# A head's value product in one burst, earlier hash sums, and key preparation moved to ScalarE and Pool

## The diff under test

`attend` does nothing in five of the six slots and all six chunks in slot 4. The hash sums move from slot 3 to slot 2. The keys of the next head are scaled in place and then rounded by ScalarE in slot 0, behind that slot's exponentials; before, Pool did this in one instruction. Their remainder moves from VectorE to Pool, in slot 1, where Pool made the remainder of the queries before; that one moves to slot 0. The queries are rounded in slot 5, for the head after the next.

```diff
-    HASH = 3
+    HASH, AT_ONCE = 2, TILES - 2
...
-        def round_keys(pair, h, n, free):
-            pool.wait_ge(k_loaded[n], 16 * pair + 16)
-            if not free:
-                pool.wait_ge(scores_ready, TILES * h - TILES)
-            gate(3)
-            nc.gpsimd.tensor_scalar(k_main[n][:, :], k_raw[n][:, :], SCALE, 1.0,
-                                    ALU.mult, ALU.mult).then_inc(k_high, 1)
...
+        def cut_keys(h, n, done):
+
+            if done is not None:
+                pool.wait_ge(normalised, done)
+                gate(3)
+            pool.wait_ge(k_high, h + 1)
+            nc.gpsimd.tensor_tensor(k_mask[n][D:P, :], k_raw[n][D:P, :], k_main[n][D:P, :].bitcast(F32),
+                                    ALU.subtract).then_inc(k_low, 1)
+            pool.wait_ge(k_low, h + 1)
+            gate(3)
...
                 if i == 0 and more:
-                    round_keys(pair + n, h + 1, 1 - n, begun == 0 and n == 0)
+                    cut_queries(h + 1, 1 - n)
                 if i == 1 and more:
-                    cut_queries(h + 1, 1 - n)
+                    cut_keys(h + 1, 1 - n, SLOTS * pair + (s - LAG_NORM) if begun or n else None)
...
+        def round_keys(pair, h, n):
+            act.wait_ge(k_loaded[n], 16 * pair + 16)
+            nc.scalar.activation(k_raw[n][:, :], k_raw[n][:, :], ACT.Copy, scale=SCALE).then_inc(k_scaled, 1)
+            act.wait_ge(k_scaled, h)
+            high_of(k_main[n][:, :], k_raw[n][:, :]).then_inc(k_high, 1)
...
                 exponentials(pair, s, bringing)
+                if i == TILES - 1 and not last:
+                    round_queries(pair + 1, n)
                 if i == 0 and not (last and n == 1):
-                    round_queries(pair + n, 1 - n)
+                    round_keys(pair + n, 2 * pair + n + 1, 1 - n)
                 if i < 2 and SLOTS * begun + s >= LAG_OUT:
                     evict(pair, s, begun)
...
-        def cut_keys(h, n):
-            dve.wait_ge(k_high, h + 1)
-            nc.vector.scalar_tensor_tensor(k_mask[n][D:P, :], k_raw[n][D:P, :], SCALE, k_main[n][D:P, :].bitcast(F32),
-                                           ALU.mult, ALU.subtract).then_inc(k_low, 1)
...
-                if i == 1 and more:
-                    cut_keys(h + 1, 1 - n)
...
-            head, c = s // TILES - LAG_PV // TILES, s % TILES
+            head, i = s // TILES - LAG_PV // TILES, s % TILES
...
-            for j in two:
-                done = mm(bank[j * D:(j + 1) * D, 6 + n, 0:HALF], v_raw[n][:, c, :],
-                          pt[n][:, c, j * HALF:(j + 1) * HALF], start=c == 0, stop=c == TILES - 1)
-            if c == TILES - 1:
-                done.then_inc(attended, 1)
+            if i != AT_ONCE:
+                return
...
+            for c in range(TILES):
+                for j in two:
+                    done = mm(bank[j * D:(j + 1) * D, 6 + n, 0:HALF], v_raw[n][:, c, :],
+                              pt[n][:, c, j * HALF:(j + 1) * HALF], start=c == 0, stop=c == TILES - 1)
+            done.then_inc(attended, 1)
```

More of the change, by code:

```diff
@@ L205, in program @@
     normalised = sem("normalised")
+    k_scaled = sem("k_scaled")
     transposed = sem("transposed")
@@ L519, in _ @@
         high_of(q_mask[0][D:P, :], q_main[0][D:P, :].bitcast(F32)).then_inc(high_moved[0], 16)
+        round_queries(0, 1)
         slots(0, 0, False)
@@ L679, in slots @@
                     bring_second(pair, s, 2 * begun)
-                if i == 1 and more:
-                    cut_keys(h + 1, 1 - n)
                 if i == HASH and more:
                     take_bits(h + 1, 1 - n)
-        cut_keys(0, 0)
+        dve.wait_ge(k_high, 1)
         dve.wait_ge(mask_zeros[0], 3)
+        nc.vector.scalar_tensor_tensor(k_mask[0][D:P, :], k_raw[0][D:P, :], SCALE, k_main[0][D:P, :].bitcast(F32),
+                                       ALU.mult, ALU.subtract).then_inc(k_low, 1)
         take_bits(0, 0)
@@ L794, in attend @@
         def attend(pair, s):
-            head, c = s // TILES - LAG_PV // TILES, s % TILES
+            head, i = s // TILES - LAG_PV // TILES, s % TILES
             n = head % 2
[L798 to L801, removed]
-            for j in two:
-                done = mm(bank[j * D:(j + 1) * D, 6 + n, 0:HALF], v_raw[n][:, c, :],
-                          pt[n][:, c, j * HALF:(j + 1) * HALF], start=c == 0, stop=c == TILES - 1)
-            if c == TILES - 1:
-                done.then_inc(attended, 1)
+            if i != AT_ONCE:
+                return
+            pe.wait_ge(copied_first, SLOTS * pair + TILES * (head + 1))
+            pe.wait_ge(copied_second, SLOTS * pair + TILES * (head + 1))
+            pe.wait_ge(v_loaded[n], 16 * pair + (16 * (head // 2) + 16))
+            for c in range(TILES):
[3 more added lines that the diff above has]
+            done.then_inc(attended, 1)
         def score_unit(pair, h, n, i, t, free):
```

## What the kernel has to compute

```python
scale = 1.0 / np.sqrt(D)
q_bits = (np.einsum('bhsd,dk->bhsk', q, proj) > 0).astype(np.int64)
k_bits = (np.einsum('bhsd,dk->bhsk', k, proj) > 0).astype(np.int64)
q_bucket = np.sum(q_bits * powers, axis=-1)
k_bucket = np.sum(k_bits * powers, axis=-1)
mask = q_bucket[:, :, :, None] == k_bucket[:, :, None, :]
scores = scale * np.matmul(q, k.transpose(0, 1, 3, 2))
scores = np.where(mask, scores, -1000000000.0)
scores = scores - np.max(scores, axis=-1, keepdims=True)
attn = np.exp(scores)
attn = attn / (np.sum(attn, axis=-1, keepdims=True) + 1e-09)
return np.matmul(attn, v)
# then: h = max(x @ w1, x @ w2, x @ w3); y = h @ w_out; out = g(y @ w_in) @ w_out2
```

## The kernel as it stood

| what | us |
| --- | --- |
| median of 3 runs | 753.27 |
| the profiled execution, its own time | 753.02 |
| its span in the trace | 751.2 |
| one head in the steady stretch (hash sums begin at 156.46 and 172.02 in the chain of waits) | 15.56 |
| hash sums of a head in that chain, eight products | 1.42 |
| TensorE busy between 80 and 200 us | 120.0 of 120.0 |
| VectorE, ScalarE, Pool busy in the same stretch | 98.6, 79.4, 85.2 |
| one ScalarE copy of three transposes (`pt`, line 474), mean | 0.490 |
| one ScalarE read of a row sum behind the exponentials (line 484), mean | 0.195 |

### One profiled run, no edit

The page is one execution under the profiler, slowest core; times in us unless marked ns, Lnnn a source line. Parts: engine busy times, 40 slices in busy tenths (PEclk is TensorE's granted clock), DMA queues, the critical chain, the costliest instruction groups (busy, mean ns, idle before and its releaser), DMA issues.

```text
span 751.2 us, 12397 instructions
## 1 busy us (share of the span) xinstructions
PE 729.0 (97%) x3988; PEld 625.5 (83%) x3988; DVE 440.9 (59%) x690; ACT 308.1 (41%) x604; POOL 393.4 (52%) x457
## 2 busy tenths in 40 slices
PE   6799999999999999999999999989999999999997
PEld 5666677667766689999989899969999999999996
DVE  6888888888887535442255555562544225555554
ACT  3566666676666621111243434331111123434343
POOL 5666867768676645243564545460433355545441
PEclk8999999999999999999999999999999999999999
DMA  4223222232223021111122211313111122211212
GB/s 164 58 58 109 86 66 67 70 113 74 65 67 104 26 85 42 63 42 46 47 84 70 70 56 56 126 42 126 56 49 42 49 70 68 72 56 56 65 33 84
DMA packets 22458, 52.17 MB, mean 69 GB/s; under 512 B 2740, under 2 KB 4916, under 8 KB 22440
## 3 DMA queue, kind: packets, MB, share of 16 engines
q1 hardware_dynamic: 20712, 48.80, 21.2%
q10 hardware_dynamic: 1728, 3.15, 1.1%
HBM read 45.29 MB, written 3.15 MB: 64 GB/s over the span
## 4 chain that ended last, share of the span: by engine, by line
PE 77%; DVE 11%; ACT 6%; issue 4%; DMA 1%; DVEq 0%; SPq 0%; ACTq 0%
PE bank L862 15%; PE bank L864 15%; PE bank L863 15%; PE bank L803 10%; PE bank L790 8%; PE bank L818 7%; DVE work_c L746 6%; PE bank L821 4%; DVE work_a L743 3%; ACT work_a L563 2%; ACT g_high L461 2%; ACT work_b L561 1%; PE bank L775 1%; PE bank L778 1%; PE bank L776 1%
## 5 line engine op out<-in xcount | busy, mean ns | idle before, releaser
L334 POOL TENSOR_TENSOR gate_cell<-identity 1x1 f32<-1x1 f32 x137 | 26.3, 192 | 328.7 <-PE bank L864 251.2
L746 DVE TENSOR_TENSOR work_c<-work_a,work_b 128x384 f32<-128x384 f32 x64 | 82.2, 1285 | 73.8 <-ACT work_a L563 73.8
L667 DVE TENSOR_REDUCE minus_max<-bank 128x1 f32<-128x768 f32 x96 | 91.7, 956 | 35.0 <-PE bank L821 32.7
L374 POOL TENSOR_SCALAR weights<-weights,row_inv,row_uniform 128x768 f32<-128x768 f32 x96 | 104.6, 1094 | 0.0
L484 ACT ACTIVATE weights<-bank,minus_max 128x768 f32<-128x768 f32 x96 | 86.4, 900 | 41.1 <-DVE minus_max L667 41.1
L424 POOL TENSOR_TENSOR ring_low<-ring_raw,ring_high 128x512 fp32r<-128x512 f32 (+2 forms) x52 | 99.6, 1915 | 4.3
L862 PE MATMUL bank<-x_high,ring_high 128*128 x288 | 96.7, 336 | 0.0
L863 PE MATMUL bank<-x_low,ring_high 128*128 x288 | 96.6, 335 | 0.0
L864 PE MATMUL bank<-x_high,ring_low 128*128 x288 | 96.5, 335 | 0.0
L862 PE MATMUL bank<-y_high,ring_high 128*128 128x384 f32 x256 | 86.9, 339 | 1.6 <-ACT work_b L561 1.6
L864 PE MATMUL bank<-y_high,ring_low 128*128 128x384 f32 x256 | 86.8, 339 | 0.0
(11 more groups left out here) (109 smaller groups left out, 1395.1 us busy)
## 6 DMA issues: line engine op xcount, KB each, us to landing
ring_raw<-w_up SPq DMA_DIRECT2D x12, 768.0 KB, 4.4
ring_raw<-w_in SPq DMA_DIRECT2D x32, 256.0 KB, 2.7
out_raw<-w_out SPq DMA_DIRECT2D x32, 256.0 KB, 2.6
q_raw<-q_t SPq DMA_DIRECT2D x16, 384.0 KB, 3.4
k_raw<-k_t SPq DMA_DIRECT2D x16, 384.0 KB, 4.1
v_raw<-v_r SPq DMA_DIRECT2D x16, 192.0 KB, 2.4
ring_raw<-w_mid SPq DMA_DIRECT2D x8, 384.0 KB, 3.0
out<-staged ACTq DMA_DIRECT2D x12, 256.0 KB, 2.5
```

What stands on the lines that cost most here:

```text
L374: nc.gpsimd.tensor_scalar(w, w, row_inv[:, col:col + 1], row_uniform[:, col:col + 1], ALU.mult, ALU.add).then_inc(normalised, 1)
L667: nc.vector.tensor_reduce(minus_max[:, s:s + 1], bank[:, 2 * (i % 2):2 * (i % 2) + 2, 0:HALF], AX.XY, ALU.max, negate=True).then_inc(max_r ...
L746: nc.vector.tensor_tensor(work_c[:, j, :], work_a[:, j, :], work_b[:, j, :], ALU.add).then_inc(g_ready, 1)
```

## Timing with the edit

Slower: a run takes 11.2% more time than it did.

The kernel after takes 837.14 us (median of 4 runs, 837.02 to 839.29) against 753.36 us before: 1.112 times as long, with a 95% interval of 1.1095 to 1.114. The profiled execution has a span of 835.3 us (751.2 before).

A forecast was written before the change was run, and what follows sets the result against it. TensorE, never resting in steady attention, was taken as the bound: 18.3 to 19 us a head against 15.56, about 3 more over some 14 heads, 42 us, with first and last heads counting less; 794 us predicted, between 774 and 810.

The forecast's parts named there:

- Slower, by a wait for the keys' remainder: Ahead of the slot 2 sums: inputs ready about 9.1 us after the burst, TensorE there at about 6, standing some 3.
- From the sums to the end of the burst: Rest of each head on TensorE: sums 1.4 us, three transpose groups and two score units 3.8, burst 4 to 4.7.
- The burst saves TensorE about 1.2 us a head: Value products in attention: one change per head instead of six, five times 0.2 us, chunks closer; 14.3 us of work.
- The remainder "now hangs on ScalarE": Key preparation: remainder needed one slot earlier, behind ScalarE's scaling and rounding of the keys (0.83 us), then 1.82 on Pool.
- The strongest way to the other side: Key preparation: ScalarE gets ahead, keys ready in time, only the burst's gain is left, 738 us; faster had chance 0.11.

## Looking back

### Why the prediction was right in its direction and too small by half

**The main cause.** Taking the hash sums in slot 2 instead of slot 3, together with the burst, makes most of the loss: with the sums alone put back into slot 3 the kernel took 776.3 us instead of 837.1, 61 of the 84 us. Ahead of the sums in slot 2 TensorE stands some 3 us a head, 47.1 us in all (2.9 us before), and the transposes and scores that VectorE and ScalarE live on stand behind them. With the sums in slot 3 TensorE does those first and then finds its inputs ready, and its clock hardly falls (mean granted clock 0.989 instead of 0.953).

**Slower, by a wait for the keys' remainder.** Right in the wait and its length, but not wholly in its path. The forecast chain from the end of the burst to the sums (scores, maximum, two exponentials, the roundings, the remainder on Pool) was 9.1 us; the trace after has 9.12 us, and a stand of 3.09 us where "some 3 us" were forecast. That the length fits so well is partly luck. The chain was to run through ScalarE's rounding of the keys; these were ready at 157.85, but Pool, with the queries' remainder and a normalisation ahead in its program, began the keys' remainder only at 158.33. And in every second steady head the eviction of the value product on ScalarE, which had no term, ended last: 18.7 of the 47.1 us.

**From the sums to the end of the burst.** This is the step that failed: 1.4 us of sums, 3.8 us of transposes and scores and 4 to 4.7 us of burst, 9.2 to 9.9 us together. Measured were 2.72, 6.06 and 4.02 us, 12.80 together (160.37 to 173.17). Two things were missing.

- The clock. After the stand the granted clock is 0.50, and sums, transposes and scores run at half rate until about 166.0. With products on zeros that fill the stand the clock stays at 1.00 in the head shown, the sums take 1.52 us, and the kernel takes 820.5 us, 17 us less. The Trainium skill, page "TensorE: Matmul & The Clock Gate", section "What's actually happening", says that TensorE's gate passes all pulses or half of them, by how busy the engine was; the windows of this trace agree, with 0.50 behind the stand and 1.00 in the burst.
- VectorE's program. The sum took three transposes and two scores at TensorE's own pace. But the bits of the sums (1.26 us) and a statistics round (0.7 us) stand in VectorE's order ahead of the copies that the transposes need; TensorE waits 1.01 us for them, and 1.67 us with the clock held. Putting the sums behind the transposes of their slot, so that VectorE gets work during the stand, gave 810.6 us, 26.5 us less, but with less of the lower clock too (mean 0.975 instead of 0.953).

With the clock held and this wait, 1.52 + 5.39 + 4.02 = 10.93 us stand where 9.2 to 9.9 were forecast; the rest up to 12.80 us is the clock. Less the stand of 1.67 us, the 5.39 us are 3.72, as the forecast's 3.8: the work was sized rightly, and the wait and the clock were left out. The head thus takes 21.9 us (21.5 on average over the 11 heads from 74.81 to 311.77), not 18.3 to 19: some 6 us more than before, where about 3 were forecast.

**The burst saves TensorE about 1.2 us a head.** Right in direction, and too small: 4.02 us instead of six times 0.80, and the first score products cost 0.55 us behind the burst and 0.35 in the other slots, five times 0.2 us; that is an estimate of 1.8 us from the chains of waits. It could not be spent. With the burst alone the kernel took 764.8 us, 11 us more than before, since VectorE stands 2.93 us around the burst and cannot catch up between two bursts: TensorE then waits for VectorE's copies and remainder.

**The remainder "now hangs on ScalarE".** Only a small part of the loss, 15 us. With the preparation of queries and keys as before, burst and slot 2 kept, the kernel took 821.7 us: TensorE still stood 2.59 us for the remainder, then on VectorE. The eviction of the value product that the sums' bank waits for, behind the exponentials of slot 1 on ScalarE, ends late too (160.00 against 160.13 for the remainder in the head shown), so by these rows an earlier remainder alone would not have freed the sums.

**The parts do not add up.** Undoing one part gives back 61 us (slot), 51 us (burst, 785.8 us without it) and 15 us (keys), 127 us in all for a loss of 84. Slot and burst need each other: without the burst TensorE comes to the sums only 0.82 us early and the clock stays at 1.00. With burst and slot 3 the new preparation cost 776.3 - 764.8 = 11.5 us. The earlier slot with neither burst nor new preparation was not run, so how much of the 785.8 us belongs to the slot and how much to the preparation is open. The trace without the burst points at the preparation too: there a statistics instruction of VectorE took 1.50 us instead of 0.17 in each steady head, until Pool had finished the queries' remainder that the change moved to slot 0, and the two stands behind it, 0.85 and 0.82 us, were most of the 2.1 us by which a head grew. This was not tested by itself.

**The strongest way to the other side**, ScalarE ahead of time and 738 us, did not come about: behind each burst ScalarE starts with nothing done.

### What to carry to other kernels

An in-order engine that waits holds up not its own work alone, but that of all engines that live on what stands behind the wait; put a late input's consumer behind the work that others need, one slot later here. A burst on the engine that sets the pace is no gain where the others need a steady supply: their idle time in the burst has to be made up between bursts. When a sum of waits is worked out, walk through each engine's program up to the next steady point, and see whether the granted clock falls behind a stand of TensorE: behind 3 us here it did, and the sums behind it took 2.72 us instead of 1.52.

### What the runs showed of the hardware that was not expected

A stand of about 3 us cost clock: 0.50 over the sums at 160.40 to 163.00. In the next head the first sums still ran at the higher level and the fall came in the midst of them (windows of the kernel after):

```profile
182.30:183.20 0.90, 0.85 (x4) 0.86 (x5) 0.00 (x0) 0.00 (x0) 0.90 (x2) 0.92 0.00 0
183.20:186.40 3.20, 3.20 (x13) 3.10 (x13) 0.37 (x1) 0.86 (x2) 1.09 (x2) 0.50 0.00 0
```

Products on zeros into unread columns held it at 1.00 over the sums of the 12 heads that had them, and they ended before the sums' inputs came, so that they cost nothing there; in one of these heads it fell later, in the burst.

Without the burst, a VectorE instruction on 128x3 elements took 1.43 to 1.51 us in 12 heads, where its median is 0.17, and in the head shown it ended within 0.02 us of a Pool remainder that ran beside it.

VectorE's remainder of the keys has a mean of 1824 ns before and 2120 ns in the kernel with burst and slot 2 but the old preparation; the one that VectorE still makes at the start of the kernel after takes 955 ns. Pool's normalisation has a mean of 1094 ns before and 976 ns after, where VectorE no longer makes that remainder. The Trainium skill, page "SBUF — State Buffer", section "Who interferes with whom", says that a VectorE instruction with two SBUF inputs and a Pool instruction that reads SBUF get in each other's way; these numbers agree.
